# Attention scores and the product with V as 64x64 matmuls on four quarters of TensorE's array

## The chip, the cores and the metric

The kernel runs on one core of a Trainium2 chip. The metric is the device time of one execution in microseconds, the median of three runs. TensorE (PE in the profile) multiplies matrices into PSUM; VectorE (DVE) and ScalarE (ACT) work elementwise; SyncE (SP) issues most DMA transfers.

## What is computed

Local attention in chunks of 64 tokens, then two feed-forward stages, all in fp32. The second is linear but for one product.

```python
q_c, k_c, v_c = (a.reshape(8, 8, 9, 64, 64) for a in (q, k, v))   # batch, heads, chunks, chunk, head_dim
scores = np.matmul(q_c, k_c.transpose(0, 1, 2, 4, 3)) / 8
scores = scores - np.max(scores, axis=-1, keepdims=True)
attn = np.exp(scores)
attn = attn / (np.sum(attn, axis=-1, keepdims=True) + 1e-09)
x = merge_heads(np.matmul(attn, v_c))          # 4608 tokens x 512
h = x @ w_in                                   # 512 -> 2048
x2 = (h * np.cos(h)) @ w_out                   # 2048 -> 512
out = ((x2 @ w1) * (x2 @ w2)) @ w3 @ w_out2    # 512 -> 1024 -> 512
```

## The kernel before

Everything is kept transposed: features on the 128 partitions, tokens along the free dimension, in nine token blocks of 512 (t or b, 0 to 8). The large matmuls split each operand into a high and a low part and take three products (`parts`, L312 to L314): 128x128 weights against 512 columns. `w3 @ w_out2` is folded into one matrix at the start (`fold_half`, 16 half steps), spilled to memory and loaded again for the second stage.

**Loops.** The opening does the fold, loads and splits the weights, and does the attention of block 0. Then `first_mlp(t)` runs for t = 0 to 8: for each of the 16 hidden tiles f it does `h_tile` (12 matmuls), then `x2_tile` of tile f-2 (12 matmuls). Between these stand the attention steps of block t+1, so its four head pairs (a *unit* is a block and a pair, j = 0 to 3) take four values of f each: scores at f%4 = 0, softmax at 1, transposes at 2, product with V at 3 (`SCORE, SOFTMAX, TRANSPOSE, ATTEND`). Then `second_mlp(t)` runs for nine blocks without attention.

**One unit.** SyncE loads k and q (`load_kq`) and v. `scores` (L345) makes 8 matmuls, one per chunk c: k of both heads lies on the two halves of the partitions, and the keys' operand has zeros in a way that one 128-row matmul gives both heads' scores side by side, 64x128, into one PSUM bank. Even chunks go to partitions 0 to 63, odd chunks to 64 to 127. `shift` (L753, L757) subtracts the row maximum, `exponentials` (L527) is on ScalarE, `normalise` (L764 to L773) divides by the row sum. `transposes` (L355) and `copy_probs_t` (L534) bring the probabilities into `pT`. `attend` (L371) makes 16 matmuls, for each chunk c and head s one of 64x64, rows on half s, output on half s of the partitions. `copy_attn` (L543) on ScalarE copies one half from each of two banks into `x_raw`, and `attn_sb` counts the copied units. `x_split_hi` (L514, ScalarE) and `x_lo_tile` (L729, VectorE) then split tile j of the next block's x.

**What sets the order.** Each engine runs its own program in order; semaphores join them. `scores(b, j)` waits directly before its matmuls for its load and for the copies of the unit before in the same buffers. `attend` has its waits ahead of the last three matmuls of the x2 tile before it. In the opening, tables give the half step of the fold ahead of which each attention step stands (`SCORES_AT = (0, 1, 6, 8)`, `TRANSPOSES_AT = (3, 4, 9, 11)`, `ATTEND_AT = (5, 7, 11, 13)`), and two sets of buffers are used; in the loop there is one set. On ScalarE the folded tile is copied (`fold_copy`, L550) and its spill issued (`fold_store`, L555) in the same program as the attention's copies; the next `fold_copy` waits for the spill.

Of the kernel before, what the change touches and what calls it, by code (L numbers as in the profile page):

```python
# [26 lines left out]
F32 = mybir.dt.float32  # L27
# [6 lines left out]
P = 128  # L34
# [42 lines left out]
def build(nc, kq, vT, w_in, w_out, w12, w3, w_out2, outT):  # L77
# [5 lines left out]
    with ctx:  # L83
# [23 lines left out]
        kq_buf = sb("kq_buf", [P, 3, TB], F32)  # L107
# [6 lines left out]
        kqb = [kq_buf[:], out_st[:, 0:3, :]]  # L114
# [17 lines left out]
        k_zeroed = sem("k_zeroed")  # L132
# [175 lines left out]
        def _(pe):  # L308
# [83 lines left out]
            def x2_tile(t, f, attend_next=None):  # L392
# [8 lines left out]
                for d in range(KT):  # L401
# [3 lines left out]
                    if attend_next and d == KT - 1:  # L405
                        attend_waits(*attend_next)
# [7 lines left out]
            def first_mlp(t, last=False):  # L414

                for f in range(F1):
                    unit, step = (t + 1, f // 4), None if last else f % 4
                    h_tile(t, f)
                    if f >= 2:
                        x2_tile(t, f - 2, unit if step == ATTEND else None)  # L420
                    elif f == 0 and is0(t):
                        fold_half(FOLD_STEPS - 1)
                    elif f == 0:
                        x2_tile(t - 1, F1 - 1)
# [9 lines left out]
            pe.wait_ge(k_zeroed, 4)  # L434
            pe.wait_ge(ident_ready, 1)
            for step in range(FOLD_STEPS - 1):
                for j in range(PAIRS):
                    if step == ATTEND_AT[j]:
                        attend(0, j)
                    if step == SCORES_AT[j]:  # L440
                        scores(0, j)
                    if step == TRANSPOSES_AT[j]:
                        transposes(0, j)
# [473 lines left out]
```

## Time and profile before

| what | value |
|---|---|
| time, median of 3 runs | 1543.99 us (1543.31 to 1546.24) |
| profiled execution, first to last instruction (span) | 1541.3 us |
| PE busy | 1529.2 us (99%) |
| DVE busy | 755.1 us (49%) |
| ACT busy | 645.2 us (42%) |
| DMA, mean rate over the span | 52 GB/s |

Busy time of PE counts the time in which at least one matmul is under way. Matmuls overlap: each record lasts longer than the distance between starts, so what a piece of PE's program costs is read from the starts around it. A row of the timeline begins with the start and the length in us; the square bracket is idle time of the engine ahead of it and what ended it.

### The profile page before, as it was taken

The numbers are of one execution on the slowest core, as the hardware profiler recorded it, in microseconds if no ns is written. First come the engines' busy times: TensorE is split into PE (matmuls) and PEld (weight loads), VectorE is DVE, ScalarE is ACT, GpSimd is POOL, SyncE is SP. The second block draws the span as 40 slices with busy tenths as digits, with TensorE's granted clock in tenths as the row PEclk, the third lists the DMA queues.
The fourth block names the chain that finished last, engine by engine and source line by source line (L and its number), as shares of the span: only waits on it lengthen the run. The fifth ranks groups of instructions, "written<-read, shape, count | busy, mean of one in ns | idle before, by whom it ended". The sixth has DMA issues, their size and how long they took to land.

```text
span 1541.3 us, 21268 instructions
## 1 busy us (share of the span) xinstructions
PE 1529.2 (99%) x8112; PEld 1250.2 (81%) x8112; DVE 755.1 (49%) x1236; ACT 645.2 (42%) x1018; POOL 0.7 (0%) x7
## 2 busy tenths in 40 slices
PE   7999999999999999999999999999999999999999
PEld 5878888888888888888888888888888888888887
DVE  6577666666666666666666675222121212212121
ACT  5665655546555455555555544122121212212121
POOL 0000000000000000000000000000000000000000
PEclk9999999999999999999999999999999999999999
DMA  9622211211102121120110212010110101001000
GB/s 293 203 81 66 83 35 28 61 40 49 41 22 67 27 61 27 34 65 23 33 57 26 69 55 96 1 55 0 54 54 0 54 0 54 32 23 54 0 27 27
DMA packets 38127, 80.12 MB, mean 52 GB/s; under 512 B 3792, under 2 KB 3792, under 8 KB 38096
## 3 DMA queue, kind: packets, MB, share of 16 engines
q1 hardware_dynamic: 36944, 77.61, 16.1%
q10 hardware_dynamic: 1152, 2.10, 0.4%
q8 instruction: 20, 0.33, 0.1%
q14 instruction: 11, 0.09, 0.0%
HBM read 58.72 MB, written 20.97 MB: 52 GB/s over the span
## 4 chain that ended last, share of the span: by engine, by line
PE 96%; DMA 2%; ACT 1%; DVE 1%; issue 0%; SPq 0%; ACTq 0%; DVEq 0%
PE banks L312 31%; PE banks L314 30%; PE banks L313 30%; PE banks L371 2%; PE banks L345 2%; DMA fold_spill<-fold_st 2%; PE banks L355 1%; ACT weights L514 0%; DMA raw<-w_out 0%; DVE weights L729 0%; ACT x_raw L543 0%; ACT fold_st L550 0%; DVE r_buf L813 0%; DVE hidden_parts L729 0%; DVE r_buf L811 0%
## 5 line engine op out<-in xcount | busy, mean ns | idle before, releaser
L312 PE MATMUL banks<-x_parts,weights 128*128 128x512 f32 x1152 | 457.9, 398 | 0.0
L314 PE MATMUL banks<-x_parts,weights 128*128 128x512 f32 x1152 | 448.9, 390 | 0.0
L313 PE MATMUL banks<-x_parts,weights 128*128 128x512 f32 x1152 | 448.9, 390 | 0.0
L312 PE MATMUL banks<-hidden_parts,weights 128*128 128x512 f32 x864 | 337.2, 390 | 0.1
L314 PE MATMUL banks<-hidden_parts,weights 128*128 128x512 f32 x864 | 336.3, 389 | 0.0
L313 PE MATMUL banks<-hidden_parts,weights 128*128 128x512 f32 x864 | 336.3, 389 | 0.0
L312 PEld LDWEIGHTS banks<-x_parts,weights 128*128 128x128 f32 x1152 | 216.3, 188 | 49.8 <-issue 5.5
L861 DVE TENSOR_TENSOR g_buf<-turns,banks 128x512 f32<-128x512 f32 x72 | 49.5, 688 | 418.8 <-ACT turns L682 418.8
L314 PEld LDWEIGHTS banks<-x_parts,weights 128*128 128x128 f32 x1152 | 216.3, 188 | 45.8
L313 PEld LDWEIGHTS banks<-x_parts,weights 128*128 128x128 f32 x1152 | 216.6, 188 | 42.0
L729 DVE TENSOR_TENSOR hidden_parts<-g_buf,hidden_parts 128x512 fp32r<-128x512 f32 x216 | 149.5, 692 | 150.6 <-ACT hidden_parts L514 150.0
L682 ACT COPY turns<-banks 128x512 f32<-128x512 f32 x72 | 42.3, 587 | 412.3 <-PE banks L314 412.3
L514 ACT CAST hidden_parts<-g_buf 128x512 fp32r<-128x512 f32 x216 | 134.1, 621 | 161.2 <-DVE g_buf L828 112.9
L312 PEld LDWEIGHTS banks<-hidden_parts,weights 128*128 128x128 f32 x864 | 162.2, 188 | 34.4 <-DVE hidden_parts L729 0.5
L314 PEld LDWEIGHTS banks<-hidden_parts,weights 128*128 128x128 f32 x864 | 162.2, 188 | 33.7
L313 PEld LDWEIGHTS banks<-hidden_parts,weights 128*128 128x128 f32 x864 | 162.2, 188 | 33.4
L567 ACT ACTIVATE r_buf<-r_buf,half_pi 128x512 f32<-128x512 f32 x144 | 104.2, 724 | 194.7 <-DVE r_buf L816 194.2
L811 DVE SCALAR_TENSOR_TENSOR r_buf<-turns,banks 128x512 f32<-128x512 int32 x144 | 98.6, 684 | 84.6 <-ACT turns L561 84.2
L828 DVE TENSOR_TENSOR g_buf<-r_buf,banks 128x512 f32<-128x512 f32 x144 | 98.9, 687 | 71.6 <-ACT r_buf L567 71.5
L561 ACT ACTIVATE turns<-banks 128x512 int32<-128x512 f32 x144 | 85.9, 596 | 90.2 <-PE banks L314 89.8
L813 DVE SCALAR_TENSOR_TENSOR r_buf<-turns,r_buf 128x512 f32<-128x512 int32 x144 | 99.7, 692 | 5.0
L816 DVE TENSOR_SCALAR r_buf<-r_buf 128x512 f32<-128x512 f32 x144 | 61.5, 427 | 4.9
(52 smaller groups left out, 821.3 us busy)
## 6 DMA issues: line engine op xcount, KB each, us to landing
kq_buf<-kq SPq DMA_DIRECT2D x68, 256.0 KB, 3.7
x_spill<-out_st SPq DMA_DIRECT2D x36, 256.0 KB, 2.1
x_raw<-x_spill SPq DMA_DIRECT2D x9, 1024.0 KB, 5.1
outT<-out_st SPq DMA_DIRECT2D x36, 256.0 KB, 2.2
v_buf<-vT SPq DMA_DIRECT2D x34, 256.0 KB, 2.7
raw<-w SPq DMA_DIRECT2D x16, 512.0 KB, 4.1
raw<-w_out SPq DMA_DIRECT2D x12, 512.0 KB, 5.5
raw<-w_in SPq DMA_DIRECT2D x8, 512.0 KB, 5.6
```

Source lines behind the costliest of these rows:

```text
L312: nc.tensor.matmul(out, w_h, x_h, start=first, stop=False)
L313: nc.tensor.matmul(out, w_h, x_l, start=False, stop=False)
L314: return nc.tensor.matmul(out, w_l, x_h, start=False, stop=last)
L514: nc.scalar.copy(dst, src).then_inc(done, 1)
L561: nc.scalar.activation(turns[:], hid[:, f % 2, :], ACT.Copy, bias=0.25, scale=0.5 / math.pi).then_inc(turns_done, 1)
L567: nc.scalar.activation(r, r, ACT.Sin, bias=half_pi[:, 0:1]).then_inc(cos_done, 1)
L729: nc.vector.tensor_tensor(dst, src, hi, ALU.subtract).then_inc(done, 1)
L811: nc.vector.scalar_tensor_tensor(r, turns[:], -TWO_PI_HI, h, ALU.mult, ALU.add).then_inc(reduced1, 1)
L813: nc.vector.scalar_tensor_tensor(r, turns[:], -TWO_PI_LO, r, ALU.mult, ALU.add).then_inc(reduced2, 1)
L816: nc.vector.tensor_scalar(r, r, R_MIN, R_MAX, ALU.max, ALU.min).then_inc(reduced3, 1)
L828: nc.vector.tensor_tensor(g, r, hid[:, f % 2, :], ALU.mult).then_inc(g_done, 1)
L861: nc.vector.tensor_tensor(g, a_sb, hid[:, 2 * ((f + 1) % 2) + 1, :], ALU.mult).then_inc(u_done, 1)
```

## The change

The scores become 64x64 matmuls, one for each chunk and head. Head s has its rows on half s of the partitions, chunk parity e its output on half e, and head s writes bank s of the unit's two banks. The zeros in the keys' buffer, their four memsets and the second of two loads per unit go. In the product with V an odd chunk's output lies on the other half, (s + c) % 2, so that the four matmuls of two chunks use the four quarters (row half, output half). ScalarE copies even and odd chunks apart, four copies of 64x(4x64) per unit, which puts the swapped halves in place. The waits of the scores stand apart, in `score_waits`, called ahead of the last three matmuls of the x2 tile before the scores; in the opening ahead of the half step of the fold before them. VectorE reads the scores from two banks; its instructions keep their number and sizes.

```diff
+        score_banks = [PS[:, b:b + 2, 0:CB // 2 * CHUNK].rearrange("p s (z j) -> p s z j", j=CHUNK) for b in (2, 0)]
...
                 positive(sp, score_mm, freed(b, j))
-                for s in range(2):
-                    part = slice(DH * s, DH * (s + 1))
-                    sp.dma_start(kqb[i][part, s:s + 2, :],
-                                 kq[j][part, bass.ts(b, 2 * TB)].rearrange("p (x t) -> p x t", x=2)
-                                 ).then_inc(kq_landed[i], 16)
+                sp.dma_start(kqb[i], kq[j][:, bass.ts(b, 2 * TB)].rearrange("p (x t) -> p x t", x=2)
+                             ).then_inc(kq_landed[i], 16)
...
+            def score_waits(b, j):
+                pe.wait_ge(kq_landed[buffers(b, j)], 16 * loads_of_set(b, j))
+                positive(pe, attn_sb, freed(b, j))
+
             def scores(b, j):
                 i = buffers(b, j)
-                pe.wait_ge(kq_landed[i], 32 * loads_of_set(b, j))
-                positive(pe, attn_sb, freed(b, j))
                 for c in range(CB):
                     z, e = c // 2, c % 2
                     cols = slice(c * CHUNK, (c + 1) * CHUNK)
-                    m = nc.tensor.matmul(banks[i][0][e * CHUNK:(e + 1) * CHUNK, z * P:(z + 1) * P],
-                                         kqb[i][:, 1, cols], kqb[i][:, 0:3:2, cols], start=True, stop=True)
+                    for s in range(2):
+                        part = slice(DH * s, DH * (s + 1))
+                        m = nc.tensor.matmul(banks[i][s][e * CHUNK:(e + 1) * CHUNK, z * CHUNK:(z + 1) * CHUNK],
+                                             kqb[i][part, 1, cols], kqb[i][part, 0, cols], start=True, stop=True)
                 m.then_inc(score_mm, 1)
...
                         part = slice(DH * s, DH * (s + 1))
-                        m = nc.tensor.matmul(banks[i][s][part, cols], vb[i][part, cols], pT[i][part, cols],
+                        half = (s + c) % 2
+                        m = nc.tensor.matmul(banks[i][s][DH * half:DH * (half + 1), cols],
+                                             vb[i][part, cols], pT[i][part, cols],
                                              start=True, stop=True)
...
                     if f >= 2:
-                        x2_tile(t, f - 2, unit if step == ATTEND else None)
+                        x2_tile(t, f - 2, waits_next)
                     elif f == 0 and is0(t):
+                        score_waits(*unit)
                         fold_half(FOLD_STEPS - 1)
                     elif f == 0:
-                        x2_tile(t - 1, F1 - 1)
+                        x2_tile(t - 1, F1 - 1, waits_next)
...
+                    if step + 1 == SCORES_AT[j]:
+                        score_waits(0, j)
                     if step + 1 == ATTEND_AT[j]:
                         attend_waits(0, j)
                 fold_half(step)
...
                 for s in range(2):
-                    part = slice(DH * s, DH * (s + 1))
-                    m = nc.scalar.copy(x_raw[part, j, :], banks[i][s][part, :])
+                    for odd in range(2):
+                        half = (s + odd) % 2
+                        m = nc.scalar.copy(chunks(x_raw[DH * s:DH * (s + 1), j, :], odd),
+                                           chunks(banks[i][s][DH * half:DH * (half + 1), :], odd))
                 m.then_inc(attn_sb, 1)
```

On PE, in the block's fifth step (f = 4), the end of x2 tile 2 and the scores of pair 1 (`attn_sb` counts units copied by ScalarE, `kq_landed0` loads). Before:

```order
L312 MATMUL banks<-hidden_parts,weights 128x512
L313 MATMUL banks<-hidden_parts,weights 128x512
L314 MATMUL banks<-hidden_parts,weights 128x512
L345 MATMUL banks<-kq_buf 64x128 [waits attn_sb,kq_landed0]
L345 MATMUL banks<-kq_buf 64x128 x7
L312 MATMUL banks<-x_parts,weights 128x512 [waits w_lo,g_done]
```

After (L310 to L312 are the three parts now):

```order
L310 MATMUL banks<-hidden_parts,weights 128x512 [waits attn_sb,kq_landed0]
L311 MATMUL banks<-hidden_parts,weights 128x512
L312 MATMUL banks<-hidden_parts,weights 128x512
L347 MATMUL banks<-kq_buf 64x64 x16
L310 MATMUL banks<-x_parts,weights 128x512 [waits w_lo,g_done]
```

The waits have moved ahead of three matmuls, and 8 matmuls of 64x128 are 16 of 64x64.

On PE in the opening, the product with V of unit (0,0) and the fold's half step 5 behind it; the scores of (0,2) come after that half step. Before:

```order
L314 MATMUL banks<-weights 128x512
L371 MATMUL banks<-probs_t_buf,v_buf 64x64 x16
L312 MATMUL banks<-weights 128x512 [waits w_lo]
L313 MATMUL banks<-weights 128x512
L314 MATMUL banks<-weights 128x512
```

After:

```order
L312 MATMUL banks<-weights 128x512
L375 MATMUL banks<-probs_t_buf,v_buf 64x64 x16
L310 MATMUL banks<-weights 128x512 [waits w_lo,attn_sb,kq_landed0]
L311 MATMUL banks<-weights 128x512
L312 MATMUL banks<-weights 128x512
```

The wait for the copies of unit (0,0) now stands directly behind its product with V; the same holds for (0,1) and half step 7.

On ACT, the copies of unit (0,0) in the opening, with what stands behind them. Before:

```order
L543 COPY x_raw<-banks 64x512 [waits attn_mm]
L543 COPY x_raw<-banks 64x512
L514 CAST x_parts<-x_raw 128x512 [waits attn_sb]
L555 DMA fold_spill<-fold_st 128x512 [waits fold_sb]
L514 CAST weights<-raw 128x512 [waits raw_landed3,fold_mm] x2
```

After:

```order
L563 COPY x_raw<-banks 64x4x64 [waits attn_mm]
L563 COPY x_raw<-banks 64x4x64 x3
L530 CAST x_parts<-x_raw 128x512 [waits attn_sb]
L576 DMA fold_spill<-fold_st 128x512 [waits fold_sb]
L530 CAST weights<-raw 128x512 [waits raw_landed3,fold_mm] x2
```

Nothing changes place on ACT; two copies have become four of half the size.

## Rows read from the trace of the kernel before

**Rows 1.** The page: busy us (share of span), instructions; the chain's shares.
```profile
PE 1529.2 (99%) x8112; PEld 1250.2 (81%) x8112; DVE 755.1 (49%) x1236; ACT 645.2 (42%) x1018; POOL 0.7 (0%) x7
...
PE 96%; DMA 2%; ACT 1%; DVE 1%; issue 0%; SPq 0%; ACTq 0%; DVEq 0%
```

**Rows 2.** Records of scores and product with V by line (count, ns min/median/max).
```profile
L345 PE MATMUL banks<-kq_buf x544: 272/273/476, 5.5 to 838.9; 128*64 128x128 f32 x182
...
L371 PE MATMUL banks<-probs_t_buf,v_buf x1088: 217/218/268, 30.5 to 857.0; 64*64 64x64 f32 x182
```

**Rows 3.** Timeline of PE (start us, us): around one product with V.
```profile
409.75 0.39 PE L314 MATMUL banks<-hidden_parts,weights 128*128 128x512 f32 x1
410.07 1.15 PE L371 MATMUL banks<-probs_t_buf,v_buf 64*64 64x64 f32 x32
...
411.49 0.39 PE L313 MATMUL banks<-x_parts,weights 128*128 128x512 f32 x1
411.72 0.40 PE L314 MATMUL banks<-x_parts,weights 128*128 128x512 f32 x1
```

**Rows 4.** Timeline of PE around one unit's scores.
```profile
416.50 0.39 PE L314 MATMUL banks<-hidden_parts,weights 128*128 128x512 f32 x1
416.82 1.09 PE L345 MATMUL banks<-kq_buf 128*64 128x128 f32 x16
...
418.41 0.39 PE L314 MATMUL banks<-x_parts,weights 128*128 128x512 f32 x1
```

**Rows 5.** Stretches (A:B us, length, PE busy, started records of L371) from one product's start.
```profile
410.00:410.10 0.10, 0.03 (x2) 1.00 0.00 0
410.00:410.20 0.20, 0.13 (x4) 1.00 0.00 0
...
410.00:411.02 1.02, 0.95 (x32) 1.00 0.00 0
```

**Rows 6.** The same of L345, from one unit's scores' start.
```profile
416.75:417.00 0.25, 0.18 (x4) 1.00 0.00 0
...
416.75:417.22 0.47, 0.40 (x8) 1.00 0.00 0
```

**Rows 7.** ACT: L543 by line (ns min/median/max); four x2 copies on the timeline.
```profile
L543 ACT COPY x_raw<-banks x72: 572/580/583, 31.7 to 859.6; 64x512 f32<-64x512 f32 x72
...
371.99 2.04 ACT L583 COPY out_st<-banks 128x512 f32<-128x512 f32 x4
```

**Rows 8.** Timeline of ACT and PE at a block's fifth step (f = 4).
```profile
389.42 1.17 ACT L543 COPY x_raw<-banks 64x512 f32<-64x512 f32 x2
...
391.26 0.39 PE L312 MATMUL banks<-hidden_parts,weights 128*128 128x512 f32 x1
```

**Rows 9.** Timeline of ACT, DVE and PE at a block's end.
```profile
363.44 1.17 ACT L543 COPY x_raw<-banks 64x512 f32<-64x512 f32 x2
...
365.29 0.69 DVE L729 TENSOR_TENSOR x_parts<-x_raw,x_parts 128x512 fp32r<-128x512 f32 x1 [1.04 <-ACT x_parts L514]
...
366.48 0.39 PE L312 MATMUL banks<-x_parts,weights 128*128 128x512 f32 x1
```

**Rows 10.** Timeline of DVE and PE: first pair's probabilities and transposes.
```profile
377.79 0.69 DVE L773 TENSOR_TENSOR exponentials<-exponentials,stats 128x512 f32<-128x512 f32 x1
...
379.29 0.60 PE L355 MATMUL banks<-ident,exponentials 128*128 128x128 f32 x4
```

**Rows 11.** The opening: PE's scores (0,1), half steps 5 and 7, transposes; ACT's copies.
```profile
16.13 1.98 PE L345 MATMUL banks<-out_st 128*64 128x128 f32 x16
...
31.61 0.50 PE L312 MATMUL banks<-weights 128*128 128x512 f32 x1
...
31.73 1.18 ACT L543 COPY x_raw<-banks 64x512 f32<-64x512 f32 x2 [0.69 <-PE banks L371]
...
39.61 0.50 PE L312 MATMUL banks<-weights 128*128 128x512 f32 x1
...
81.67 0.66 PE L355 MATMUL banks<-ident,exponentials 128*128 128x128 f32 x4 [0.44 <-DVE exponentials L773]
```

More of the change, by code:

```diff
@@ L106, in build @@
         r, g = r_buf[:], g_buf[:]
-        kq_buf = sb("kq_buf", [P, 3, TB], F32)
+        kq_buf = sb("kq_buf", [P, 2, TB], F32)
         v_buf = sb("v_buf", [P, TB], F32)
@@ L110, in build @@
         pt_buf = sb("probs_t_buf", [P, TB], F32)
-        kqb = [kq_buf[:], out_st[:, 0:3, :]]
+        kqb = [kq_buf[:], out_st[:, 0:2, :]]
         vb = [v_buf[:], out_st[:, 3, :]]
@@ L390, in h_tile, with x2_tile @@
                 m.then_inc(h_mm, 1)
-            def x2_tile(t, f, attend_next=None):
+            def x2_tile(t, f, waits_next=None):
                 pe.wait_ge(g_lo, F1 * t + f + 1)
@@ L404, in x2_tile @@
                         positive(pe, x2_sb, KT * t - KT + d + 1)
-                    if attend_next and d == KT - 1:
-                        attend_waits(*attend_next)
+                    if waits_next and d == KT - 1:
+                        waits_next()
                     m = parts(acc[:, d, :], weight(F1 + f, d * P), (G[:, f % 2, 0, :], G[:, f % 2, 1, :]),
@@ L417, in first_mlp, with waits_next @@
                     unit, step = (t + 1, f // 4), None if last else f % 4
+                    waits_next = None
+                    if step == SCORE:
+                        def waits_next(unit=unit):
+                            score_waits(*unit)
+                    if step == ATTEND:
+                        def waits_next(unit=unit):
+                            attend_waits(*unit)
                     h_tile(t, f)
                     if f >= 2:
-                        x2_tile(t, f - 2, unit if step == ATTEND else None)
+                        x2_tile(t, f - 2, waits_next)
                     elif f == 0 and is0(t):
+                        score_waits(*unit)
                         fold_half(FOLD_STEPS - 1)
                     elif f == 0:
-                        x2_tile(t - 1, F1 - 1)
+                        x2_tile(t - 1, F1 - 1, waits_next)
                     if step == SCORE:
@@ L431, in first_mlp @@
                 x2_tile(t, F1 - 2)
-            pe.wait_ge(k_zeroed, 4)
             pe.wait_ge(ident_ready, 1)
@@ L440, in _ @@
                     if step == SCORES_AT[j]:
+                        if j == 0:
+                            score_waits(0, j)
                         scores(0, j)
@@ L443, in _ @@
                         transposes(0, j)
+                    if step + 1 == SCORES_AT[j]:
+                        score_waits(0, j)
                     if step + 1 == ATTEND_AT[j]:
@@ L534, in copy_probs_t, with chunks @@
                 nc.scalar.copy(pT[i], banks[i][1]).then_inc(probs_t_sb, 1)
+            def chunks(ap, odd):
+                return ap.rearrange("p (z e t) -> p z e t", e=2, t=CHUNK)[:, :, odd, :]
             def copy_attn(b, j):
@@ L736, in weight_lo, with heads @@
                 split_lo(W[:, c, 1, :], raw[:, n % RING, :], W32[:, c, 0, :], w_lo)
-            for i in range(2):
-                nc.vector.memset(kqb[i][DH:P, 0, :], 0.0).then_inc(k_zeroed, 1)
-                nc.vector.memset(kqb[i][0:DH, 2, :], 0.0).then_inc(k_zeroed, 1)
             def rows(ap):
-                return ap.rearrange("p (z j) -> p z j", j=CHUNK)
+                return ap.rearrange("p (z s j) -> p s z j", s=2, j=CHUNK)
+            def heads(col):
+                return col.rearrange("p (s z) -> p s z", s=2)
             def spread(col):
-                return col.unsqueeze(2).broadcast_to([P, CB, CHUNK])
+                return heads(col).unsqueeze(3).broadcast_to([P, 2, CB // 2, CHUNK])
             def shift(b, j):
@@ L752, in shift @@
                 dve.wait_ge(score_mm, u + 1)
-                nc.vector.tensor_reduce(stats[:, i, 0, :], rows(banks[i][0]), AX_X, ALU.max).then_inc(row_max, 1)
+                nc.vector.tensor_reduce(heads(stats[:, i, 0, :]), score_banks[i], AX_X, ALU.max).then_inc(row_max, 1)
                 positive(dve, probs_t, freed(b, j))
                 dve.wait_ge(row_max, u + 1)
-                nc.vector.tensor_tensor(rows(E[i]), rows(banks[i][0]), spread(stats[:, i, 0, :]),
+                nc.vector.tensor_tensor(rows(E[i]), score_banks[i], spread(stats[:, i, 0, :]),
                                         ALU.subtract).then_inc(shifted, 1)
@@ L763, in normalise @@
                 dve.wait_ge(exp_done, u + 1)
-                nc.vector.tensor_reduce(stats[:, i, 1, :], rows(E[i]), AX_X, ALU.add).then_inc(row_sum, 1)
+                nc.vector.tensor_reduce(heads(stats[:, i, 1, :]), rows(E[i]), AX_X, ALU.add).then_inc(row_sum, 1)
                 dve.wait_ge(row_sum, u + 1)
@@ L887, in heads_t @@
     def heads_t(a):
-        return np.ascontiguousarray(a.transpose(1, 3, 0, 2)).reshape(PAIRS, 2, DH, NB, TB)
-    qh, kh = heads_t(q), heads_t(k)
-    kq = np.stack([np.stack([kh[:, 0], qh[:, 0]], 3), np.stack([qh[:, 1], kh[:, 1]], 3)], 1)
+        return np.ascontiguousarray(a.transpose(1, 3, 0, 2)).reshape(PAIRS, P, NB, TB)
+    kq = np.stack([heads_t(k), heads_t(q)], 3)
     def column_tiles(w, n):
```

1 line of the change is left out of this document (removed).

## Prediction

> **What bounds the kernel now.** I read the page first. The span is 1541.3 us and TensorE (PE) is busy 99% of it; the chain that ended last is PE for 96% [rows 1]. So the time is a sum of what PE executes, and a change pays only what it takes out of PE's row of work or adds as a stall in it. The three-part matmuls (L312 to L314) are untouched. Of the attention the change touches the scores (L345) and the product with V (L371). Their records overlap, so I cost one unit (a token block b and a head pair j) by start times. Around one product with V the last L314 before starts at 409.75 and the third large matmul after it at 411.72: 1.97 us for three steps that take 0.227 each without it (411.49 to 411.72), so the unit's product costs 1.97 - 0.68 = **1.29 us** [rows 3]. The scores: 418.41 - 416.50 - 0.68 = **1.23 us** [rows 4]. There are 36 units, 32 of them in the main loop and four in the opening.
>
> **How PE spends these.** An fp32 matmul of the source appears as two records. By the medians a record of 64 columns lasts 218 ns and one of 128 columns 273 [rows 2], so 64 columns stream in some 55 ns. Thirty-two records of 55 ns one after the other would need 1.76 us, but the stretch lasts 1.15 [rows 3]. The counts of started records say why: 2 by 410.10, 4 by 410.20, all 32 by 411.02 [rows 5]. Records start two at a time, 14 pairs in 0.82 us or one every 0.058. The two of a pair sit on different quarters: in L371 s=0 uses rows and columns 0 to 63, s=1 uses 64 to 127. The scores are the same with twice the columns: pairs every 0.11 us, 4 records by 417.00 and 8 by 417.22 [rows 6]. So **half of the array's 64x64 quarters idle**, and the limit in both is the quarter, not the number of instructions.
>
> **The change part by part.**
>
> Scores: 16 matmuls of 64 columns go round four quarters instead of 8 of 128 columns on two halves. That is 32 records. Four at a time make 8 steps of 0.058 = 0.47 us instead of 8 steps of 0.11 = 0.87. Gain **0.40 us** a unit. Product with V: still 32 records, but swapping the output half for odd chunks fills all four quarters: 8 steps instead of 16, 0.93 to 0.47; I take **0.45** for it, leaving 0.01 for the later starts in a four. The switch to and from 64x64 stays (both had it). Four in flight is not shown by any row; the bounds are two in flight, as in [rows 5] (then 32 records take 0.93: scores lose 0.06 less a shorter last record, the product gains nothing), and four. I take four, because within a pair the second record starts with the first, so starting is no limit as far as [rows 5] go, and the quarters share no bank: each row half writes its own bank, each column half its own partitions.
>
> The Trainium skill, TensorE: Matmul & The Clock Gate, section on the back-to-back issue gap, speaks against this: between 1 and 64 columns a matmul is said never to start sooner than some 25 ns after the last. Pairs that start within one count in [rows 5] do not show that floor for different quarters, but their mean, 29 ns, does not exclude it either; as an estimate from that page 32 records would take 0.80 us, gains would fall to 0.07 and 0.13 a unit, and the time would be about 1541 us.
>
> ScalarE (ACT): the two 64x512 copies of L543 become four of 64x256, since odd chunks lie in the other half. No row has a 256-column copy. Bounds: half of 580 ns, and 580 (no cheaper). Back-to-back copies of 512 columns start 0.49 us apart, (2.04 - 0.58)/3 [rows 7], so half the columns should save 0.24: I take 0.34 us. Four make about 1.39 against 1.17 for the pair: **+0.22 us** a unit (0 to +1.19). Two new things end late because of it.
>
> (a) Fifth step of every block (f=4). The wait for the copied product (attn_sb) moves in front of the last three matmuls of the x2 tile; these three and the scores queue behind it on PE, and VectorE's row maximum and every later step of PE wait for them. At the first pair of each block ACT runs late: it has just copied four x2 tiles and loaded two tables, and its chain with VectorE runs on its own from the block's first h tile, ahead of which PE cannot push it. Copies end at 389.42 + 1.17 = 390.59; the hoisted place is the L312 at 391.26, whose weight load leads by 0.22 [rows 8]. Margin 0.45. After: less 0.05 for the semaphore, less 0.85 that PE comes earlier (0.40 + 0.45), less 0.22 for the copies: **-0.67 us**, so PE stalls. At the other pairs the copies end over 2 us ahead.
>
> (b) Block end. The last pair's copies start when ACT has cast the hidden tile (363.44), then the cast and VectorE's split of x tile 3 end at 365.29 + 0.69 = 365.98; PE's fourth K step starts at 366.48, load at 366.26 [rows 9]. Margin 0.28. After: -0.05, -0.45, -0.22: **-0.44 us**. With 8 blocks (a) and (b) give back 5.4 + 3.5 us.
>
> Two more margins I leave at zero cost: the transposes of each block's first pair (probabilities end at 377.79 + 0.69 = 378.48, PE at 379.29 less 0.22 load [rows 10]; the cover is 0.59 and the scores take 0.40 of it), and the wait of L371 for its transposed probabilities at the same pair. If the scores gain 0.1 more, each would cost that.
>
> Opening (to 82 us). PE works almost without a gap, yet a chain of ACT copies and spills of the folded weights ends at the same place: the transposes at 81.67 wait 0.44 us for VectorE [rows 11]. PE gains there: scores(0,1), where records are longer and the 16 last 1.98 us, about 0.9 [rows 11]; two further scores 0.8; four products 1.8; scores(1,0) 0.4. It loses: the hoisted waits of scores(0,2) and (0,3) now stand directly behind products (0,0) and (0,1), before a half tile of the fold, and need their copies. Copies of (0,0) started at 31.73 after 0.69 us of waiting for PE [rows 11]; ACT is free at 31.04, so they end about 32.4 and PE resumes at 32.5 instead of 31.61 [rows 11]. After product (0,1) it resumes at some 41.3 (its copies, behind ACT's weights, then end there) instead of 39.61 [rows 11]. So PE is +0.9 after the first, +1.3 after scores(0,3), and back to 0 after the remaining products and scores; but the exponentials of pair 3 and the fold copies behind them on ACT come 1.3 late, two later copies add 0.4, and the spills behind them shift with them. The opening **loses 1.5 us** (0 to 2.5), not gains.
>
> At nothing: four memsets at the start (VectorE was waiting for weights), one load of kq in place of two on SyncE (issued a whole unit ahead), VectorE's reductions over two banks (the same 512 elements; bound 0 to +0.1 a unit, hidden except at the first pair).
>
> **Sum.** 31 scores x 0.40 + 32 products x 0.45 = 26.8 gained; 5.4 + 3.5 + 1.5 = 10.4 given back. Net -16.4. The profiled span is 1541.3 and the median of the runs 1543.99, so 2.7 us lie around the span and stay; 1544.0 - 16.4 = **1527.6 us**, 1.1% faster.
>
> **Rivals.**
>
> Two at a time stays (slower). Place: every unit. If records of four quarters still leave in pairs, 29 ns each, the product gains nothing and the scores cost 0.05 more; no stall (a) or (b), as PE no longer comes early ((a) 0.40 + 0.05 - 0.22, (b) 0.23 - 0.22). 1.6 us, and the opening's two hoisted waits cost PE about 1.5 each (31.61 to 33.1, and the like after product (0,1)), less the 0.44 of slack: +2.7. Sum 1544.0 + 4.3 = 1548.3. For it: no row shows three in flight, and the mean of [rows 5]. Against: the scores of [rows 6] start their pairs together, and the pair's spacing follows the columns. It decides for slower when a four takes as long as two pairs; above 0.09 us for a four the gain shrinks fast.
>
> In between: a four takes some 0.09 us (22 ns a record). Scores gain 0.17, the product 0.23, 12.7 in all; stalls 0.22 each at (a) and (b), 3.5; opening 2. About 1537. The skill's floor above, 0.10 us for a four, would be the slow end of this case.
>
> Copies no cheaper: four of 580 ns. Then (a) is 1.64 and (b) 1.41, 24.4 us for 8 blocks, and the opening loses 4.5; 1544.0 - 26.8 + 28.9 = 1546. For it: the fixed part of a copy is only derived; against: start-to-start 0.49.
>
> **How the numbers follow.** Forecast 0.60, 1517 to 1533 alone (no stall anywhere: 1517; copies of 0.40 and 2.5 in the opening: 1532.4). In between 0.14 (1533 to 1541), two at a time 0.18 (1544 to 1553), copies no cheaper 0.08 (1540 to 1547). The range 1514 to 1548 leaves out about half of the second and a little below. Within 0.2% (1540.9 to 1547.1) is about what a measurement can tell from no change. Faster: 0.58 + 0.12 = 0.70. Same: 0.14. Slower: 0.16.
>
> **What would show it.** Counts of started records: 4, 8, 12 at 0.06 us apart in both kinds, and each unit's cost near 0.83 us. Copies of ACT near 0.34 us. A wait of PE for copied products at the first pair of each block, some 0.7 us, one for x tile 3 of some 0.4, 8 times each. In the opening a PE wait behind products (0,0) and (0,1), and a longer one at the first transposes. I am wrong if records still start in pairs, if a copy costs over 0.45 us, or if PE waits nowhere: then 1517.

## The result and the profile after

The changed kernel takes **1526.7 us** (1525.6 to 1527.1, four runs) where the kernel before took 1545.1 on the same chip (1543.3 to 1548.0): ratio 0.988, 95% interval 0.9865 to 0.9889. The profiled span fell from 1541.3 to 1525.3 us. In the code after, the scores are L347, the product with V L375, the transposes L357, the three parts L310 to L312, ScalarE's copies L563 and VectorE's split L750.

The page of the changed kernel, busy line and chain (answers to [rows 1]):

```profile
PE 1503.7 (99%) x8688; PEld 1221.1 (80%) x8688; DVE 751.5 (49%) x1232; ACT 653.6 (43%) x1090; POOL 0.7 (0%) x7
...
PE 83%; ACT 7%; DVE 7%; issue 2%; DMA 1%; ACTq 0%; SPq 0%; DVEq 0%
```

PE's busy time fell by 25.5 us and the span by only 15.9. PE's share of the chain went from 96% to 83%: the chain now passes through ScalarE and VectorE for 14% of the span.

PE's timeline around one product with V and one unit's scores (start us, us), as [rows 3] and [rows 4]:

```profile
404.36 0.39 PE L312 MATMUL banks<-hidden_parts,weights 128*128 128x512 f32 x1
404.68 0.69 PE L375 MATMUL banks<-probs_t_buf,v_buf 64*64 64x64 f32 x32
...
405.87 0.40 PE L312 MATMUL banks<-x_parts,weights 128*128 128x512 f32 x1
...
410.65 0.39 PE L312 MATMUL banks<-hidden_parts,weights 128*128 128x512 f32 x1
410.97 0.69 PE L347 MATMUL banks<-kq_buf 64*64 64x64 f32 x32
...
412.17 0.40 PE L312 MATMUL banks<-x_parts,weights 128*128 128x512 f32 x1
```

Read as before: 405.87 - 404.36 - 0.68 = 0.83 us for the product, where it was 1.29; 412.17 - 410.65 - 0.68 = 0.84 for the scores, where they were 1.23. Over all units of the loop the medians are 0.831 and 0.832 us.

Stretches from the start of that product (A:B us, length, busy of PE and of its weight loads with the records of L375 started), as [rows 5]:

```profile
404.60:404.70 0.10, 0.02 (x4) 0.02 (x4) 1.00 0.00 0
404.60:404.82 0.22, 0.14 (x8) 0.14 (x12) 1.00 0.00 0
404.60:404.88 0.28, 0.20 (x12) 0.20 (x16) 1.00 0.00 0
404.60:404.94 0.34, 0.26 (x16) 0.26 (x20) 1.00 0.00 0
```

Four records start where two did, and from the second four on four more every 0.06 us. From the first to the last record of a unit 0.477 us pass; before it was 0.93 (product) and 0.82 (scores).

ScalarE's copies (ns min/median/max), as [rows 7]:

```profile
L563 ACT COPY x_raw<-banks x144: 357/367/373, 30.2 to 844.2; 64x256 f32<-64x256 f32 x144
```

What PE's weight loads wait for at the two places, from 85 to 860 us (us in total, times, longest):

```profile
PEld banks L310 <- issue: 5.3, 8, 0.7
PEld banks L310 <- DVE x_parts L750: 4.7, 8, 0.6
```

These are the two stalls that were forecast, eight times each. A row of weight loads shows a wait of PE's program best, since the load leads its matmul. At the fifth step (f = 4, as [rows 8]):

```profile
384.51 1.50 ACT L563 COPY x_raw<-banks 64x256 f32<-64x256 f32 x4
...
385.47 0.39 PE L312 MATMUL banks<-hidden_parts,weights 128*128 128x512 f32 x1
...
386.15 0.47 PE L310 MATMUL banks<-hidden_parts,weights 128*128 128x512 f32 x1 [0.30 <-ACT x_raw L563]
...
386.46 0.39 PE L311 MATMUL banks<-hidden_parts,weights 128*128 128x512 f32 x1
```

Two steps take 386.46 - 385.47 = 0.99 us instead of 0.45: a stall of 0.54. In the first block it is 0.33, in the others 0.53 to 0.56, 4.1 in all eight. At the block end (as [rows 9]):

```profile
358.65 1.50 ACT L563 COPY x_raw<-banks 64x256 f32<-64x256 f32 x4
...
360.83 0.69 DVE L750 TENSOR_TENSOR x_parts<-x_raw,x_parts 128x512 fp32r<-128x512 f32 x1 [1.36 <-ACT x_parts L530]
361.01 0.39 PE L312 MATMUL banks<-x_parts,weights 128*128 128x512 f32 x1
...
361.58 0.50 PE L310 MATMUL banks<-x_parts,weights 128*128 128x512 f32 x1 [0.17 <-DVE x_parts L750]
...
361.91 0.40 PE L311 MATMUL banks<-x_parts,weights 128*128 128x512 f32 x1
```

Here 0.90 instead of 0.45, a stall of 0.45, and 3.5 in all eight.

The opening, PE and ACT on the timeline (as [rows 11]; the bracket is idle time ahead):

```profile
29.07 0.69 PE L375 MATMUL banks<-probs_t_buf,v_buf 64*64 64x64 f32 x32
30.17 1.50 ACT L563 COPY x_raw<-banks 64x256 f32<-64x256 f32 x4
...
31.77 0.71 PE L310 MATMUL banks<-weights 128*128 128x512 f32 x1 [2.00 <-issue]
...
42.22 0.47 PE L310 MATMUL banks<-weights 128*128 128x512 f32 x1 [1.67 <-issue]
...
45.15 0.69 PE L347 MATMUL banks<-out_st 64*64 64x64 f32 x32
...
47.44 0.63 ACT L543 ACTIVATE r_buf<-r_buf 128x512 f32<-128x512 f32 x1 [1.56 <-DVE r_buf L776]
...
83.57 0.65 PE L357 MATMUL banks<-ident,exponentials 128*128 128x128 f32 x4 [0.59 <-DVE exponentials L792]
```

PE stands for 2.00 us behind product (0,0) and 1.67 behind (0,1), each time until ScalarE's copies are done. The first transposes of the loop come at 83.57 where they came at 81.67 [rows 11]. Behind the first pause PE also ran slower. A stretch there (PE, its weight loads, DVE, ACT, POOL, then the granted clock):

```profile
32.00:33.00 1.00, 1.00 (x3) 0.81 (x3) 0.65 (x1) 0.84 (x2) 0.00 (x0) 0.50 1.04 406
```

A granted clock of 0.50 is the lower level, 1.2 GHz: matmuls start 0.427 us apart instead of 0.227, from 32.28 to 35.26.

Cut in three, the time went this way. The loop is counted from its first transposes to the last record of the last product; seven of the eight block ends lie in it. Each line is one profiled execution.

| kernel | opening, us | loop, us | rest, us | span |
|---|---|---|---|---|
| before | 81.67 | 775.37 | 684.21 | 1541.3 |
| changed | 83.57 | 757.04 | 684.74 | 1525.3 |
| late waits in the loop | 82.62 | 753.73 | 684.68 | 1521.0 |
| opening's waits put back | 78.19 | 757.21 | 684.72 | 1520.1 |
| one of them put back | 83.54 | 757.03 | 684.78 | 1525.3 |
| scores alone | 83.31 | 764.38 | 684.19 | 1531.9 |
| product alone | 81.76 | 764.24 | 684.69 | 1530.7 |
| chunks in another order | 82.49 | 763.38 | 684.45 | 1530.3 |
| one copy | 78.66 | 749.85 | 684.23 | 1512.7 |
| one copy, late waits | 78.27 | 749.70 | 684.24 | 1512.2 |

The changed kernel and the one with late waits in the loop run the same program in the opening, and their openings differ by 0.95 us. Differences of that size in this column are not shown to come from an edit.

### The profile page after: what moved, and what is told of

Its sections match the earlier page's. It is cut to its first block, busy times and chain, and to the rows that moved or that the text cites. A ratio compares the mean times of both kernels' runs of the same rounds, so it can differ in the third digit from the quotient of the medians.

```text
span 1525.3 us, 22368 instructions
## 1 busy us (share of the span) xinstructions
PE 1503.7 (99%) x8688; PEld 1221.1 (80%) x8688; DVE 751.5 (49%) x1232; ACT 653.6 (43%) x1090; POOL 0.7 (0%) x7
## 4 chain that ended last, share of the span: by engine, by line
PE 83%; ACT 7%; DVE 7%; issue 2%; DMA 1%; ACTq 0%; SPq 0%; DVEq 0%
PE banks L310 27%; PE banks L312 26%; PE banks L311 26%; DVE g_buf L847 2%; ACT x_raw L563 1%; ACT r_buf L588 1%; DVE r_buf L832 1%; DVE r_buf L830 1%; DVE x_parts L750 1%; PE banks L347 1%; ACT turns L582 1%; PE banks L357 1%; PE banks L375 1%; ACT out_st L604 1%; ACT hidden_parts L530 1%
## 5 line engine op out<-in xcount | busy, mean ns | idle before, releaser
L310 PE MATMUL banks<-x_parts,weights 128*128 128x512 f32 x1152 | 459.0, 398 | 1.3 <-DVE x_parts L750 1.2
L312 PE MATMUL banks<-x_parts,weights 128*128 128x512 f32 x1152 | 449.4, 390 | 0.0
L310 PE MATMUL banks<-hidden_parts,weights 128*128 128x512 f32 x864 | 337.8, 391 | 2.2 <-ACT x_raw L563 2.1
L312 PE MATMUL banks<-hidden_parts,weights 128*128 128x512 f32 x864 | 336.4, 389 | 0.0
L310 PEld LDWEIGHTS banks<-x_parts,weights 128*128 128x128 f32 x1152 | 216.2, 188 | 51.3 <-DVE x_parts L750 5.0
L312 PEld LDWEIGHTS banks<-x_parts,weights 128*128 128x128 f32 x1152 | 216.2, 188 | 46.2
L750 DVE TENSOR_TENSOR hidden_parts<-g_buf,hidden_parts 128x512 fp32r<-128x512 f32 x216 | 149.5, 692 | 150.7 <-ACT hidden_parts L530 150.1
L310 PEld LDWEIGHTS banks<-hidden_parts,weights 128*128 128x128 f32 x864 | 162.1, 188 | 39.5 <-issue 5.3
L312 PEld LDWEIGHTS banks<-hidden_parts,weights 128*128 128x128 f32 x864 | 162.1, 188 | 33.8
```

Source lines behind the costliest of these rows:

```text
L310: nc.tensor.matmul(out, w_h, x_h, start=first, stop=False)
L312: return nc.tensor.matmul(out, w_l, x_h, start=False, stop=last)
L750: nc.vector.tensor_tensor(dst, src, hi, ALU.subtract).then_inc(done, 1)
```

## The experiments

The kernel before was run beside the kernels of each group: 1544.2 us (1543.0 to 1550.5, nine runs) beside those on the loop's waits, the opening's waits, the scores alone and one copy; 1543.8 (1542.4 to 1549.0, nine runs) beside the other four.

**Each kind of matmul alone.** First the scores on four quarters with the product and the copies as before:

```diff
-                        half = (s + c) % 2
-                        m = nc.tensor.matmul(banks[i][s][DH * half:DH * (half + 1), cols],
-                                             vb[i][part, cols], pT[i][part, cols],
+                        m = nc.tensor.matmul(banks[i][s][part, cols], vb[i][part, cols], pT[i][part, cols],
                                              start=True, stop=True)
...
+                    part = slice(DH * s, DH * (s + 1))
+                    m = nc.scalar.copy(x_raw[part, j, :], banks[i][s][part, :])
```

> The changed kernel with the product with V as before: two quarters and two copies of 64x512; the scores stay on four. Theory: the product costs 1.29 again, 32 x 0.455 = 14.6 us more, but PE then comes 0.45 later to (a) and (b) and ACT copies in 1.17 instead of 1.50, so both stalls vanish, 7.8 us back: 1533.5. Rival (the terms simply add, without the stalls): 1541.

Measured 1532.3 us (1532.2 to 1533.7), ratio 0.992 (0.9892 to 0.9939). Scores cost 0.832, the product 1.285 as before, and PE waits nowhere in the loop: the terms don't simply add, the two stalls go with the faster product and its four copies.

Then the product and the copies of the change, with the scores as before.

> The kernel before with the product with V on four quarters and ScalarE's four copies, the scores untouched (8 matmuls of 64x128, waits directly ahead of them). Theory (each kind gains by its own quarters, and the stall at the block end comes from longer copies against an earlier PE): the product costs 0.83 us a unit where it cost 1.29, so 32 x 0.46 = 14.7 us less in the loop and up to 1.8 in the opening; scores stay at 1.23; PE waits for x tile 3 at the block end, about 0.4 us 8 times (3.2); no wait of PE at f=4, since the scores' wait stands behind the x2 tile. About 1544.2 - 14.7 - 1.8 + 3.2 = 1531. Rival: the quarters gain only in the whole, because the scores next to the product keep the stream of records fed: then the product stays near 1.29 and the time near 1544. Together with the run that has only the scores on four quarters the two gains should add up to those of the changed kernel.

Measured 1532.2 us (1532.0 to 1533.1), ratio 0.992 (0.9894 to 0.9939). The product costs 0.831, the scores 1.234. PE's timeline at a block end:

```profile
361.81 0.39 PE L314 MATMUL banks<-x_parts,weights 128*128 128x512 f32 x1
362.38 0.50 PE L312 MATMUL banks<-x_parts,weights 128*128 128x512 f32 x1 [0.18 <-DVE x_parts L737]
```

The stall at the block end is there in full (0.57 us between starts), the one at f = 4 is not. So the stall at the block end needs only a faster product and longer copies. The 1.8 us that I gave the opening didn't come (81.76 against 81.67). The two kinds gain on their own: without stalls the loop would be 11.0 us shorter with the scores and 11.1 + 3.1 (its seven stalls at the block end) with the product, 25.2 together; the changed kernel's loop lost 18.3 plus 7.1 of stalls (4.1 + 3.0), 25.5.

**The order of the quarters.** The changed kernel with its chunks in another order:

```diff
             def scores(b, j):
...
-                for c in range(CB):
+                for c in (0, 2, 1, 3, 4, 6, 5, 7):
...
             def attend(b, j):
...
-                for c in range(CB):
+                for c in (0, 2, 4, 6, 1, 3, 5, 7):
```

> The changed kernel with another order of chunks: scores 0,2,1,3,4,6,5,7 and the product 0,2,4,6,1,3,5,7. In the scores two matmuls in a row then use the same quarter of each row half before the other output half has its turn; in the product the first eight matmuls use only two quarters and the last eight the other two. Theory A (a record starts as soon as its quarter is free, but records are taken in program order with only a little look ahead): the product falls back to two at a time, 1.29 us a unit, 32 x 0.46 = 14.7 us more, the stalls at the block end (3.5) go, about 1538; the scores lie between 0.83 and 1.29. Theory B (any waiting record whose quarter is free may start, however far behind): both stay at 0.83 and the time at 1526.7.

Measured 1532.8 us (1531.9 to 1533.7), ratio 0.992 (0.9898 to 0.9943). The scores cost 0.874, the product 1.107: between the two theories. Stretches from the start of one product (records of L375 started):

```profile
405.90:406.24 0.34, 0.30 (x11) 0.30 (x13) 1.00 0.00 0
405.90:406.30 0.40, 0.36 (x14) 0.36 (x18) 1.00 0.00 0
405.90:406.43 0.53, 0.49 (x22) 0.49 (x24) 1.00 0.00 0
```

Records start in pairs until ten have started (the eleventh is there by 406.24); then, by 406.30, four more instead of two, by 406.43 eight more, and in pairs again to the end. The first eight matmuls are sixteen records on two quarters, so the first records of the other two quarters start when about six of the sixteen are still waiting. That a record belongs to the second group is worked out from these counts and from its length (267 ns, as the first record of each quarter has it, against 218); no row names the quarter. The scores of this run give the same number. There eight records on two quarters stand ahead of the first for the other two (records of L347 started, from one unit's scores' start):

```profile
412.50:412.54 0.04, 0.01 (x2) 0.01 (x2) 1.00 0.00 0
412.50:412.57 0.07, 0.04 (x4) 0.04 (x4) 1.00 0.00 0
```

The third and fourth start 0.03 us after the first two, all four are 267 ns long, and six of the eight are waiting. PE looks ahead, then, but by some six records: even and odd chunks must alternate in the program for all four quarters to be busy from the start.

**Where the loop's waits stand.** The waits of the scores and of the product go ahead of the last matmul of the x2 tile, not of the last three:

```diff
                 nc.tensor.matmul(out, w_h, x_l, start=False, stop=False)
+                if before_last:
+                    before_last()
                 return nc.tensor.matmul(out, w_l, x_h, start=False, stop=last)
...
-                    if waits_next and d == KT - 1:
-                        waits_next()
                     m = parts(acc[:, d, :], weight(F1 + f, d * P), (G[:, f % 2, 0, :], G[:, f % 2, 1, :]),
-                              f == 0, f == F1 - 1)
+                              f == 0, f == F1 - 1, waits_next if d == KT - 1 else None)
```

> The changed kernel, with the waits of scores and product in the loop moved from ahead of the last three matmuls of the x2 tile to ahead of the last one. Theory (stall (a) is the copies' lateness against an early wait): the 0.53 us that PE stands at the first pair of blocks shrinks by two matmul steps, 0.45, to about 0.1; 8 blocks give about 3.5 us, 1523.2 against 1526.7. The rest of the profile (0.83 us a unit, the stall of 0.44 at the block's end) stays. Rival (the early wait pays for itself, because PE must have the 64x64 matmuls queued well ahead): the first records of scores and product come later, a unit costs over 0.9 instead of 0.83, and the time is the same or above 1526.7.

Measured 1522.9 us (1521.8 to 1523.9), ratio 0.986 (0.9831 to 0.9879). ACT and PE at a fifth step:

```profile
382.34 1.49 ACT L563 COPY x_raw<-banks 64x256 f32<-64x256 f32 x4
...
383.72 0.39 PE L311 MATMUL banks<-hidden_parts,weights 128*128 128x512 f32 x1
...
383.97 0.47 PE L314 MATMUL banks<-hidden_parts,weights 128*128 128x512 f32 x1
```

The copies end at 383.83 and the waiting matmul starts at 383.97, 0.25 after the one before it instead of 0.227. The stall at f = 4 is nearly gone, the one at the block end unchanged, the loop 3.3 us shorter. Up to 0.15 us a block is left of it, most of this in the scores behind the late wait, which cost 0.91 to 0.93 at the first pairs of seven blocks and 0.83 everywhere else: so far, and no further, the rival holds. The stall at f = 4 was the wait's place, two matmuls of cover. The span fell by 4.3 us; the other 0.95 lies in the opening, whose program is the changed kernel's.

**The opening's waits.** Both waits that stood behind products (0,0) and (0,1) go back directly ahead of the scores, and so does that of scores (0,1), which stood ahead of the fold's first half step; the loop stays as changed:

```diff
                     if step == SCORES_AT[j]:
-                        if j == 0:
-                            score_waits(0, j)
+                        score_waits(0, j)
                         scores(0, j)
...
-                    if step + 1 == SCORES_AT[j]:
-                        score_waits(0, j)
```

> The changed kernel, with the scores' waits in the opening back directly ahead of the scores (the loop is as changed). Theory (the early waits behind products (0,0) and (0,1) cost PE 2.0 and 1.7 us, and the pause of 2.0 brings matmuls of 0.43 us at a granted clock of 0.50 for another 1.6): none of these; the transposes of unit (1,0) come some 1.5 to 2 us before the 83.57 of the changed kernel, and the time is about 1525. Rival (the copies and spills on ACT set the opening's end whatever PE does): transposes at 83.5, 1526.7.

Measured 1522.4 us (1521.9 to 1523.1), ratio 0.985 (0.983 to 0.9877): more than expected. PE and ACT in the opening:

```profile
32.38 0.69 PE L347 MATMUL banks<-kq_buf 64*64 64x64 f32 x32
...
39.52 0.69 PE L347 MATMUL banks<-out_st 64*64 64x64 f32 x32
...
42.14 0.63 ACT L540 ACTIVATE r_buf<-r_buf 128x512 f32<-128x512 f32 x1 [1.11 <-DVE r_buf L773]
```

Scores (0,3) start at 39.52 instead of 45.15, 5.6 us earlier; ScalarE's exponentials of that pair at 42.14 instead of 47.44, 5.3 earlier; the first transposes of the loop at 78.19 instead of 83.57, 5.4 earlier. The shift passes through undiminished, on PE itself: in both executions the chain that ended last runs over PE from product (0,0) to the scores ahead of the loop, with the pauses in it, and PE's losses there are 2.00 + 1.67 of pauses and some 1.6 of half clock, 5.3 together. Product (0,0) starts at 28.80 instead of 29.07, so the third wait has little part in it. By the medians of the runs the gain is 4.3 us (1526.7 to 1522.4).

To divide the 5.4 us, only the first of the two waits behind the products, that of scores (0,2), goes back.

> The changed kernel with one of the opening's two early waits put back, that of scores (0,2) behind product (0,0); that of (0,3) behind product (0,1) stays. Putting both back moved the first transposes of the loop from 83.6 to 78.2 us and the time by 4.3 us. Theory: the pause of 2.0 us behind product (0,0) and the half-clock stretch behind it (some 1.6 us more) are most of this: transposes at some 80 us, time 1526.7 - 3.6 = 1523.1, PE still pauses some 1.7 us behind product (0,1), and no stretch has a granted clock below 1.0. Rival: the time is set by ScalarE's spills behind the copies of either unit, and one early wait left in place is enough for the loss: transposes at 82 us or later, time above 1525.

Measured 1526.7 us (1525.8 to 1527.1), ratio 0.988 (0.9855 to 0.9901), as the changed kernel: the rival held. PE and ACT:

```profile
37.46 0.59 ACT L571 COPY fold_st<-banks 128x512 f32<-128x512 f32 x1 [1.30 <-DMA fold_spill<-fold_st]
...
40.59 0.47 PE L310 MATMUL banks<-weights 128*128 128x512 f32 x1 [3.07 <-issue]
...
45.10 0.69 PE L347 MATMUL banks<-out_st 64*64 64x64 f32 x32
...
47.38 0.63 ACT L543 ACTIVATE r_buf<-r_buf 128x512 f32<-128x512 f32 x1 [1.56 <-DVE r_buf L776]
```

```profile
42.00:43.00 1.00, 1.00 (x4) 0.81 (x3) 0.00 (x0) 0.00 (x0) 0.00 (x0) 0.50 0.94 338
```

PE reached product (0,1) 3 us earlier, at 36.82, but its copies did not end before 40.49 on ScalarE: they stand behind a copy of a folded tile that waited 1.30 us for the spill of the one before. So PE stood 3.07 us instead of 1.67, and the half clock came behind this pause instead. Scores (0,3) start at 45.10, where they started at 45.15. The one early wait that stays is enough for nearly the whole loss, 3.07 + 1.6 us; the kernel with only the other one put back was not run.

**One copy.** The scores of odd chunks exchange the heads' banks and v of odd chunks lies with its heads exchanged in memory, so that the probabilities arrive on the other row half and the product's outputs on their own half. One ScalarE copy of 128x512 a unit replaces four. Both row halves then write the same bank at a time, on different partitions.

```diff
-                        m = nc.tensor.matmul(banks[i][s][e * CHUNK:(e + 1) * CHUNK, z * CHUNK:(z + 1) * CHUNK],
+                        m = nc.tensor.matmul(banks[i][s ^ e][e * CHUNK:(e + 1) * CHUNK, z * CHUNK:(z + 1) * CHUNK],
...
-                        m = nc.tensor.matmul(banks[i][s][DH * half:DH * (half + 1), cols],
+                        m = nc.tensor.matmul(banks[i][e][DH * half:DH * (half + 1), z * CHUNK:(z + 1) * CHUNK],
...
+                nc.scalar.copy(x_raw[:, j, :].rearrange("p (z e t) -> p e z t", e=2, t=CHUNK), score_banks[i]
+                               ).then_inc(attn_sb, 1)
...
+    v_pairs = v_pairs.reshape(PAIRS, 2, CHUNK, TOKENS // CHUNK // 2, 2, DH)
+    v_pairs = np.stack([v_pairs[:, :, :, :, 0], v_pairs[:, ::-1, :, :, 1]], axis=4)
```

> The changed kernel with another placing of the same four quarters: the odd chunks' heads are swapped ahead of the transposes (scores of row half s and column half e go to bank s xor e, v of odd chunks lies swapped in memory), so the product's output lands on its own half, even chunks in one bank and odd ones in the other, and ACT copies a unit with one instruction of 128x512. Two row halves then write one bank at a time, on different partitions. Theory (stalls (a) and (b) are the four copies, 1.50 us): the copy takes some 0.6 us, both stalls go (0.53 + 0.44 for each of 8 blocks, 7.8 us), the opening gains about 1: 1518. A unit stays at 0.83 for both. Rival 1 (row halves that write one bank take turns): a unit costs some 1.25 for scores and product, and the time is 1540 or more. Rival 2 (PE waits there for something else): 1526.7.

Measured 1514.6 us (1514.5 to 1515.4, five runs), ratio 0.980 (0.9784 to 0.9824): faster than both kernels, and by 3 us more than the theory's 1518. The loop gained 7.2 us, near its 7.8; the opening gained 4.9 (83.57 to 78.66) where it had about 1. The copy (ns min/median/max), and PE around one product:

```profile
L561 ACT COPY x_raw<-banks x36: 579/581/588, 29.4 to 831.0; 128x512 f32<-128x512 f32 x36
```

```profile
372.23 0.39 PE L312 MATMUL banks<-hidden_parts,weights 128*128 128x512 f32 x1
372.55 0.69 PE L376 MATMUL banks<-probs_t_buf,v_buf 64*64 64x64 f32 x32
...
373.74 0.40 PE L312 MATMUL banks<-x_parts,weights 128*128 128x512 f32 x1
```

The four copies' 1.50 us become 0.58, both stalls of the loop vanish, and the unit's product still costs 373.74 - 372.23 - 0.68 = 0.83: row halves that write one bank on different partitions do not hinder each other here. The Trainium skill, TensorEngine Tiling (Array Packing), section Restrictions and Gotchas, says that different row tiles cannot access the same PSUM bank simultaneously; no cost of that shows in this row.

With the waits of the two earlier experiments added to it:

> The version with one copy of 128x512 a unit, and both edits of the waits: in the loop ahead of the last matmul of the x2 tile in place of the last three, in the opening directly ahead of the scores. In the one-copy version PE still stood about 1.07 us behind product (0,0) and 0.80 behind (0,1) (they cost 1.91 and 1.63 us in place of 0.83), and nowhere in the loop. Theory: these 1.9 us go and nothing else changes: 1514.6 - 1.9 = 1512.7. Rival: the opening's end is set by ScalarE and the spills once PE no longer stands there (the one-copy version reached the transposes at 78.7 us, the version with the opening's waits put back 78.2): then at most 0.5 us, 1514.1.

Measured 1513.6 us (1513.1 to 1514.5, five runs), ratio 0.9795 (0.9776 to 0.9814). The interval overlaps the one before; the spans differ by 0.5 us. The pauses in the opening are gone (products (0,0) and (0,1) cost 0.83 again), but the transposes come only 0.4 us earlier. Product (0,0), with one copy alone and in this version:

```profile
28.35 0.69 PE L376 MATMUL banks<-probs_t_buf,v_buf 64*64 64x64 f32 x32
29.80 0.69 PE L378 MATMUL banks<-probs_t_buf,v_buf 64*64 64x64 f32 x32
```

It starts 1.45 us later in this execution. For 1.1 of that, scores (0,1) fell into a stretch in which matmuls start 0.427 us apart and cost 1.96 us, where they cost 0.84 with one copy alone. The kernel with the opening's waits put back has the same waits there, and its scores (0,1) cost 0.84 too, so that stretch is not shown to belong to the edit. Behind product (0,0) the 1.9 us of the theory come in full; 1.9 less 1.45 are the 0.4. The rival's reason, ScalarE's copies and spills, is not what the trace shows: from product (0,0) to the scores ahead of the loop the chain runs over PE.

## Why the prediction was right

The forecast was 1527.6 us, the time is 1526.7, and the reason given was the reason. That the sum came so near is in part luck: the stall at f = 4 was put 1.3 us too high, the transposes 0.9 and the opening 0.4 too low. The steps, with what they measured:

| term | predicted, us | measured, us |
|---|---|---|
| scores, 31 in the loop | -12.4 | 31 x (1.241 - 0.847) = -12.2 |
| product with V, 32 | -14.4 | 32 x (1.301 - 0.847) = -14.5 |
| stall at f = 4, 8 times | +5.4 | +4.1 |
| stall at the block end, 8 times | +3.5 | +3.5 |
| opening | +1.5 | +1.9 (+0.95 in the execution with late waits in the loop) |
| transposes, 32 | 0 | +0.9 |
| sum | -16.4 | -16.3; the span lost 15.9 |

(The measured unit costs are taken over the twenty matmuls behind a unit, since the starts behind it stay up to 8 ns wide for some ten of them.) By the medians the time fell by 18.4 us, more than this sum: the four runs of the kernel before spread from 1543.3 to 1548.0, and the steps are read from one execution of each. The prediction's 2.7 us around the span came from setting a median beside the span of one execution; where a run's time and span are on record they differ by 1.8 (1527.1 and 1525.3).

**Four in flight** was the term without a row, and the chances of the rivals hung on it. It held: records start in fours 0.06 us apart, and each kind gains on its own. The rival of two at a time (1548) and the one in between (1537) are out: 32 records in 0.477 us are one every 15 ns. The Trainium skill's floor of some 25 ns between short matmuls (TensorE: Matmul & The Clock Gate, section on the back-to-back issue gap) does not bind across quarters here. The order of the quarters showed the condition behind it that the prediction did not name: PE looks only some six records ahead, so the full gain rests on even and odd chunks that alternate.

**ScalarE's copy** was taken at 0.34 and is 0.367, four in 1.50 instead of 1.39. The derivation by start distances was near, a little low, and copies no cheaper (0.58 each) are out. The bound for that rival should have been 4 x 0.58 - 1.17 = 1.15 us, not 1.19; the forecast doesn't use it.

**The stall at f = 4** was over-sized, 0.67 against 0.53. The copies started 1.84 us ahead of the hoisted matmul before (389.42 to 391.26, [rows 8]) and 1.19 after (384.51 to 385.70, where the matmul was due). PE gained 0.65 us on ScalarE, not the 0.85 of its two faster units. Counted from ScalarE's first step behind the block's first hidden tile (367.36 before, 362.57 after), PE's place came 0.77 earlier and ScalarE's copies 0.12: its chain isn't wholly on its own. With the copies' 0.33, and nothing for the semaphore: 0.65 + 0.33 - 0.45 = 0.53.

**The stall at the block end** came out in place, number and size. Its parts: the copies start 3.04 us ahead of PE's step before (363.44 to 366.48, [rows 9]) and 2.59 after, so PE gained the 0.45 as predicted; the copies are 0.33 longer, not 0.22. By these the stall would be 0.50; it is 0.45.

**The opening** had the right mechanism in its first half, a PE that waits behind products (0,0) and (0,1), to 31.77 us where I had 32.5 and to 42.22 where I had 41.3, and exponentials of pair 3 that come late. Behind them the chain of the changed kernel runs over PE, and not over the copies of folded tiles and their spills. The exponentials come 2.2 us late (47.44 after), not 1.3. Before:

```profile
45.22 0.63 ACT L527 ACTIVATE r_buf<-r_buf 128x512 f32<-128x512 f32 x1 [1.94 <-DVE r_buf L757]
```

The half clock behind the pause, some 1.6 us, was not foreseen. The reading beside it failed: I took ScalarE's copies and spills for a limit that would hold the opening at 81.7 anyway. With the waits put back it ends at 78.2, 3.5 us ahead of the kernel before. PE's own gain reaches the end there, and the early waits cost not the 1.5 us of the forecast but 5.4 between these two executions, 4.3 by the medians. That the 1.5 still came near the measured 1.9 is luck: the loss by the early waits and the gain without them were both too small in it.

**The margins left at zero** were nearly that: the transposes cost 28 ns more each, 0.9 us in all, in every unit and also where nothing stalls. The excess comes with the scores: over the twenty matmuls behind the transposes it is there with the scores alone (5.03 us, before 5.00) and not with the product alone (5.00). Why, no run here tells.

## What to carry to other kernels

Small matmuls on the four quarters of the array run at once if neighbours in the program go to different quarters; here that halved the stream of the product's 32 records, and each kind of matmul gained by itself. What a faster PE gives back is found by taking, for each wait, the margin between the producer's end and the waiting matmul, and subtracting both the time that PE arrives earlier and the time that the producer takes longer. Where the layout allows it, put swapped halves in place in the operands and not in the copies behind: one copy in place of four gave another 12 us here, 7 in the loop and 5 in the opening.

## What the runs showed of the hardware

**The half clock in the opening.** Behind a pause of PE of 2.00 us (changed kernel), of 3.07 us (one wait put back) and of 1.71 us (late waits in the loop) the granted clock fell to 0.50 for about 3 us and matmuls started 0.427 us apart, some 1.6 us in all. The last of these:

```profile
30.89 0.47 PE L310 MATMUL banks<-weights 128*128 128x512 f32 x1 [1.71 <-issue]
...
32.00:33.00 1.00, 1.00 (x4) 0.73 (x3) 0.17 (x1) 0.00 (x0) 0.00 (x0) 0.50 0.96 358
```

Behind pauses of 1.67 us (changed kernel, late waits), of 1.65 us twice (chunks in another order) and of 1.32 us twice (scores alone) the granted clock stayed at 1.00. So the length of the pause is not shown to decide alone, and the fall doesn't come in every execution: of four of the changed kernel, one has a mean granted clock of 1.000. A wait in a stretch where PE otherwise never rests can cost more than its length.

**Records out of the program's order.** With chunks ordered by quarter, records of later matmuls start while some six earlier ones wait for their quarter, in the scores as in the product.

**One bank, two row halves.** Outputs of both row halves to the same bank at the same time, on different partitions, cost nothing (0.83 us a unit either way).
